# Starting the routed tiles before the dense pass has ended: five tiles planned from half of the counts

## The chip, the cores and the metric

The kernel runs on one core of a Trainium2 chip. The metric is the device time of one launch in microseconds. Five engines work side by side: PE (TensorE, matrix multiplication), DVE (VectorE), ACT (ScalarE), POOL (GpSimd) and SP (SyncE, here only an issuer of DMAs). Each runs its own instructions in order and waits on semaphores for the others.

## The reference

Three parts follow one another; the second and the third are mixtures of 8 experts over 3,072 tokens of width 384 with a hidden width of 1,024.

```python
# 1: linear attention with decay, 4 x 8 heads, 768 steps, width 48
state = alpha_t[:, None] * state + outer(k_t, v_t);  y_t = q_t @ state
# 2: dense mixture: every expert sees every token
P = exp(x @ w_gate - max); 8 rounds of row and column normalisation
x2 = sum_e P[:, e] * (relu(x @ w1[e]) @ w2[e])
# 3: routed mixture: each token goes to its two best experts
noisy = x2 @ w_gate + log1p(exp(x2 @ w_noise)) * noise
top2, weights = two largest of noisy, their softmax
out[t] = sum over the two experts e of weight * (relu(x2[t] @ w1[e]) @ w2[e])
```

## The kernel before, in words

Every product with expert weights is made of three fp32r matmuls (high part by high part, and the two mixed ones), so weights, tokens and hidden values are split: ACT or POOL writes a high part (`w_hi`, `x_hi`, `h_hi`, `xg_hi`), DVE or POOL the rest (`w_lo`, `x_lo`, `h_lo`, `xg_lo`). `up` (L1107) multiplies tokens by `w1` into the hidden banks `ps_h`, `down` (L1116) multiplies the hidden values by `w2` into `ps_o`.

**Dense part.** A unit is half an expert (512 hidden columns); there are 16. A dense step is one unit on 384 tokens, and 8 steps make a unit. In a step PE does 36 `up` matmuls in four groups and then 36 `down` matmuls in four groups; ACT and DVE split the hidden values between them. In the last unit (`routed_step`) a step also finishes 384 rows of `x2`, and routing of these rows trails behind: in step j, rows of step j-1 are turned (`turn_token`) and multiplied by the gates (`gate_token`), ACT computes softplus, and DVE picks two experts for step j-2 (`choose`), PE counts (`ranks`), DVE gives each choice a place in its expert's list (`give_places`), and POOL writes the places to a list in memory (the `slots` DMAs at L446, six for 384 tokens). SP stores the finished rows to `x2`.

**Between the parts.** After the last dense step the routing of steps 6 and 7 is still to do. Then the planner on DVE (L929 to L948) turns the eight counts into 31 tiles: each has an expert and a first slot. SP waits for all lists (`s_list`), loads the first tile's slots, POOL gathers its tokens, PE turns them (L1236), ACT and DVE split them.

**Routed part.** A tile is 256 list places of one expert. For each half of the expert PE does 36 `up` matmuls of 256 columns (L1107) and 24 `down` matmuls (L1116); in one half it also turns the next tile's tokens. ACT splits the next half's weights (`w_hi`, L634), splits hidden values (L651) and weights the outputs (`ys`, L662); DVE does `w_lo` (L954), `xg_lo` (L961), `h_lo` (L972). POOL gathers tokens two tiles ahead (`fetch`) and adds results to the output (`scatter`); SP loads weights into `raw2` (`prefetch`). Tile 0 is the exception: its weights go through `raw` and are split by POOL (L411, L417). Buffers `raw2`, `xg`, `xg_hi`, `xg_lo` and `ys` lie where `x_hi` and `x_lo` lay.

The order of work on every engine is the order of the program text; there is no scheduler.

Of the kernel before, what the change touches and what calls it, by code (L numbers as in the profile page):

```python
# [13 lines left out]
P = 128  # L14
# [27 lines left out]
SC = SLOTS // P  # L42
NB = 3
PRIMED = 1

# [16 lines left out]
def recurrence_and_experts(nc, qka, v, wts, w_route, w_noisy, noise, out):  # L62
# [4 lines left out]
    with ctx:  # L67
# [60 lines left out]
        count = sb("count", [P, 3, E])  # L128
# [7 lines left out]
        x_hi = sb("x_hi", [P, KD, N], FP32R, stack=inner)  # L136
        x_lo = sb("x_lo", [P, KD, N], FP32R, stack=inner)
        inner.close()
        raw2 = sb("raw2", [P, 2, W1C + W2C])
        slot_in = sb("slot_in", [P, 2, RS, 2])  # L140
        slot_out = sb("slot_out", [P, 2, RS, 2])
# [3 lines left out]
        ys = sb("ys", [P, 2, RS, DM])  # L145
# [58 lines left out]
        s_x2 = sem("x2_stored")  # L204
        s_zero = sem("padding_written")
        s_place = sem("places_ready")
        s_list = sem("slots_written")
# [8 lines left out]
        s_free = sem("outputs_free")  # L216
# [22 lines left out]
        def turn_half(tile):  # L239

            return 1 if isinstance(tile, int) and tile == 0 else 0
# [5 lines left out]
        def _(sp):  # L247
# [33 lines left out]
            with sp.Fori(1, E * 2 + 2) as u:  # L281
                sp.wait_ge(s_spl, 2 * u + PRIMED)
                sp.dma_start(raw[:], wts[u]).then_inc(s_raw, 16)
            for j in range(TS):
                sp.wait_ge(s_ac, SUB * ((2 * E - 1) * TS + j + 1) + PRIMED)
                sp.dma_start(x2[j * TW:(j + 1) * TW].rearrange("(s p) d -> p s d", p=P),
                             acc[:, SUB * j:SUB * (j + 1), :]).then_inc(s_x2, 16)
# [14 lines left out]
            sp.wait_ge(s_list, 32 * TT)  # L302
            load_slots(0, slot_in, 0, s_slot)
            load_slots(0, slot_out, 0, s_slo)
            sp.wait_ge(s_plan, 1)

            def prefetch(tile, p, last=False):

                expert, row = expert_of(tile + 1), first_slot(tile + 1)
                for half in range(2):  # L310
                    if isinstance(tile, int) and tile == 0:
                        sp.wait_ge(s_od, 2 * E * TS * FC + PRIMED)
                        sp.wait_ge(s_gat[0], 16 * RS)
                    else:
                        sp.wait_ge(s_wl, 2 * (2 * tile + half) + 2)
                    load_unit(expert, half)
                    if half == 0:
                        if not last:
                            sp.wait_ge(s_gt, RS * (tile + 1) + PRIMED)
                            load_slots(first_slot(tile + 2), slot_in, p, s_slot)  # L320
                        sp.wait_ge(s_free, tile + 2)
                        load_slots(row, slot_out, 1 - p, s_slo)

            load_slots(first_slot(1), slot_in, 1, s_slot)
            prefetch(0, 0)
            with sp.Fori(0, TILES // 2 - 1) as pair:
                for p in range(2):
                    prefetch(2 * pair + p + 1, 1 - p)
            prefetch(TILES - 2, 1, True)
            sp.wait_ge(s_add, 16 * RS * TILES)  # L330
            sp.wait_ge(s_x2, 16 * TS)
# [3 lines left out]
        def _(pool):  # L335
            pool.sem_inc(s_spl, PRIMED)
            pool.sem_inc(s_pr, PRIMED)
            pool.sem_inc(s_free, 2)
# [27 lines left out]
            def low_part(i, p):  # L366

                pool.wait_ge(s_xc, 2 * i + 2)
                pool.tensor_tensor(x_lo[:, :, bass.ts(i, P)], xT[:, p].rearrange("p (k t) -> p k t", k=KD),
                                   x_hi[:, :, bass.ts(i, P)].bitcast(FP32), ALU.subtract).then_inc(s_xs, 1)  # L370
# [10 lines left out]
            def batch(b, first, last):  # L381
                for c in range(C):
# [5 lines left out]
                    if not (first and c == 0):  # L388
                        low_part(i - 1, (c - 1) % 2)
# [40 lines left out]
            low_part(B * C - 1, (C - 1) % 2)  # L430
# [5 lines left out]
            split_unit(2 * E, 0)  # L436
# [3 lines left out]
            for t in range(TT):  # L440
                if t % SUB == 0:
                    if t == TT - 2 * SUB:
                        split_part(2 * E + 1, 1, 0)
                    pool.wait_ge(s_place, t // SUB + 1)
                for k in range(2):
                    pool.indirect_dma_start(slots, bass.IndirectOffsetOnAxis(ap=places[:, t, k:k + 1], axis=0),  # L446
                                            record[:, t, k, :], None).then_inc(s_list, 16)

            def scatter(tile, p, pair):

                pool.wait_ge(s_ys, RS * (tile + 1) + PRIMED)
                pool.wait_ge(s_slo[p], 16 * (pair + 1))
                pool.sem_inc(s_mark, 1)
# [3 lines left out]
                pool.wait_ge(s_add, 16 * RS * (tile + 1))  # L457
                pool.sem_inc(s_free, 1)

            def fetch(tile, p, pair):  # L460

                pool.wait_ge(s_gt, RS * (tile - 1) + PRIMED)
                pool.wait_ge(s_slot[p], 16 * (pair + 1))
                pool.sem_inc(s_mark, 1)
                for s in range(RS):
                    pool.indirect_dma_start(xg[:, p, s], None, x2,
                                            bass.IndirectOffsetOnAxis(ap=slot_in[:, p, s, 0:1].bitcast(INT32), axis=0))\
                        .then_inc(s_gat[p], 16)

            pool.wait_ge(s_x2, 16 * TS)  # L470
            pool.wait_ge(s_slot[0], 16)
            for s in range(RS):
                pool.indirect_dma_start(xg[:, 0, s], None, x2,
                                        bass.IndirectOffsetOnAxis(ap=slot_in[:, 0, s, 0:1].bitcast(INT32), axis=0))\
                    .then_inc(s_gat[0], 16)
            split_part(2 * E + 1, 1, 1)
            fetch(1, 1, 0)
            with pool.Fori(0, (TILES - 2) // 2) as pair:
                for p in range(2):
                    fetch(2 * pair + p + 2, p, pair + 1)  # L480
                    scatter(2 * pair + p, p, pair)
            fetch(TILES - 1, (TILES - 1) % 2, (TILES - 1) // 2)
            for tile in range(TILES - 3, TILES):
                scatter(tile, tile % 2, tile // 2)


        @block.scalar
        def _(act):
            for primed in (s_xr, s_lc, s_kr, s_ys):
                act.sem_inc(primed, PRIMED)  # L490
            act.sem_inc(s_wh, 4)

            def feed(i, p):

                act.wait_ge(s_xt, i + 1)
# [3 lines left out]
                act.activation(x_hi[:, :, bass.ts(i, P)],  # L499
# [27 lines left out]
            def batch(b, first, last):  # L527
                for c in range(C):
# [5 lines left out]
                    if not (first and c == 0):  # L534
                        feed(i - 1, 1 - p)
# [72 lines left out]
            feed(B * C - 1, (C - 1) % 2)  # L608
# [10 lines left out]
            routed_step(1)  # L619
            with act.Fori(2, TS) as j:  # L620
                routed_step(j)
            take_rows(TS - 1)
            for t in range(SUB):
                take_turned(TS - 1, t, ps_o[t])
            gap_exp(TS - 2)
            softplus(TS - 1)
            gap_exp(TS - 1)

            def high_weights(n, half, step, m):

                if m == 0:
                    act.wait_ge(s_raw2[half], 16 * step)
                    act.wait_ge(s_dn, FC * (n - 1) + PRIMED)
                act.activation(split[half][m][0][:], raw2[:, half, PARTS[m]], ACT.Copy).then_inc(s_wh, 1)  # L634

            def take_tokens(tile, p):
                for s in range(RS):
                    act.wait_ge(s_gt, RS * tile + s + 1 + PRIMED)
                    act.activation(xg_hi[:, p, :, s * P:(s + 1) * P],
                                   ps_turned[s][:, 0:DM].rearrange("p (k t) -> p k t", k=KD),  # L640
                                   ACT.Copy).then_inc(s_gh, 1)

            def run_step(tile, p, last):
                for half in range(2):
                    n = 2 * tile + half

                    more = not (last and half == 1) and not (isinstance(tile, int) and tile == half == 0)
                    for f in range(FC):
                        act.wait_ge(s_ph, n * FC + f + 1)
                        act.wait_ge(s_dn, n * FC + PRIMED)  # L650
                        act.activation(h_hi[:, f, 0:RW], ps_h[f][:, 0:RW], ACT.Relu).then_inc(s_rh, 1)  # L651
                    if more:
                        high_weights(n + 1, 1 - half, tile + half, 0)
                    if half == turn_half(tile) and not last:
# [3 lines left out]
                act.wait_ge(s_dn, 2 * FC * (tile + 1) + PRIMED)  # L658
                act.wait_ge(s_slo[p], 16 * (tile // 2 + 1))
                act.wait_ge(s_free, tile + 1)  # L660
                for s in range(RS):
                    act.activation(ys[:, p, s], ps_o[s][:, 0:DM], ACT.Copy,  # L662
                                   scale=slot_out[:, p, s, 1:2]).then_inc(s_ys, 1)

            take_tokens(0, 0)
            run_step(0, 0, False)
            run_step(1, 1, False)
# [7 lines left out]
        def _(dve):  # L675
            for primed in (s_st, s_ac, s_gl):
                dve.sem_inc(primed, PRIMED)
            dve.sem_inc(s_wl, 4)
# [200 lines left out]
            def give_places(j):  # L879

                at, AT = slice(0, SUB), bass.ds(j * SUB, SUB)
                dve.wait_ge(s_rank, j + 1)
                dve.scalar_tensor_tensor(tmp[:, 1, at], place[:, at], float(N),
# [17 lines left out]
            def routed_step(j):  # L901
# [8 lines left out]
                else:  # L910
                    low_hidden(j + LAST_UNIT)
                    if j == 1:
# [3 lines left out]
            for j in range(3):  # L916
                routed_step(j)
            done, routed = steps.base + steps.n, 25
            with dve.Fori(3, TS) as j:
                steps.at((j - 3) * routed + done)  # L920
                routed_step(j)
                assert steps.n == routed
            steps.at(done + (TS - 3) * routed)
            choose(TS - 2)
            take_logits(TS - 1)
            give_places(TS - 2)
            choose(TS - 1)
            give_places(TS - 1)
# [379 lines left out]
```

## Time and profile before

| | us |
|---|---|
| median of 3 runs (lowest, highest) | 2416.26 (2415.73, 2418.62) |
| the profiled execution | 2419.67 |
| its span, first to last instruction | 2417.9 |
| PE busy | 2346.0 (97%) |
| DVE, ACT, POOL busy | 1076.9, 720.0, 538.4 |
| mean granted TensorE clock | 0.986 |

A PE that is 97% busy leaves some 72 us of the span in which it does nothing. Most engines' idle time costs nothing, since PE sets the pace; what matters is where PE itself stands still, which instruction ends each such stretch, and whether the clock it is granted is then full (1.00) or half (0.50).

### The profile page before, as it was taken

To read this page: it belongs to the slowest core of one execution; us is meant where nothing else is said; L and a number is where in the kernel's file an instruction comes from. 1 tells how busy PE (TensorE), PEld (TensorE's weight loads), DVE (VectorE), ACT (ScalarE), POOL (GpSimd) and SP (SyncE) were. 2 spreads that over 40 slices of the span, in tenths; PEclk is the share of its full clock that TensorE was granted. 3 is DMA by queue.
4 is the path that set the end of the run, shared out by engine and by line. 5 is a ranking of instruction groups with operands and counts; after the bars stand their busy time and mean duration, and the time that the engine had idled before them with its cause. 6 is when DMAs were issued, how large, how long until landed. Compare 5 with 4: busy or idle time off the path is not lost.

```text
span 2417.9 us, 41960 instructions
## 1 busy us (share of the span) xinstructions
PE 2346.0 (97%) x14791; PEld 2341.0 (97%) x14791; DVE 1076.9 (45%) x1881; ACT 720.0 (30%) x1295; POOL 538.4 (22%) x353
## 2 busy tenths in 40 slices
PE   7999999999999999999999999999993999999998
PEld 7999999999999999999999999999993999999998
DVE  9962444333333333333323333323453666666664
ACT  5651111111111111111111111111441655555554
POOL 5662202012020120201202102021235232323222
PEclk9999999999999999999999999999995999999999
DMA  6561000000000000000000000000322677777774
GB/s 157 119 177 52 26 0 26 0 26 26 0 26 0 26 26 0 26 0 26 26 0 26 0 26 26 0 26 0 66 39 73 198 226 227 223 217 228 214 227 136
DMA packets 49058, 178.04 MB, mean 74 GB/s; under 512 B 15328, under 2 KB 33760, under 8 KB 39040
## 3 DMA queue, kind: packets, MB, share of 16 engines
q1 hardware_dynamic: 34592, 153.15, 20.5%
q0 software_dynamic: 14432, 24.44, 4.5%
q8 instruction: 21, 0.34, 0.1%
q14 instruction: 13, 0.11, 0.0%
HBM read 154.12 MB, written 23.45 MB: 73 GB/s over the span
## 4 chain that ended last, share of the span: by engine, by line
PE 95%; DVE 2%; DMA 1%; issue 1%; ACT 0%; POOL 0%; DVEq 0%; ACTq 0%; SPq 0%; POOLq 0%
PE bank L1116 44%; PE bank L1107 43%; PE bank L1028 2%; PE bank L1046 2%; PE bank L1236 1%; PE bank L1043 1%; PE bank L1056 1%; PE bank L1008 1%; PE bank L1017 1%; PE bank L1175 0%; DMA slots<-record,places 0%; PE bank L1169 0%; PE bank L1000 0%; ACT xrow L576 0%; DVE acc L784 0%
## 5 line engine op out<-in xcount | busy, mean ns | idle before, releaser
L1116 PE MATMUL bank<-w_hi,h_hi 128*128 128x384 f32 x2032 | 685.3, 337 | 2.8 <-issue 2.8
L1116 PE MATMUL bank<-w_lo,h_hi 128*128 128x384 f32 x2032 | 680.0, 335 | 0.0
L1116 PE MATMUL bank<-w_hi,h_lo 128*128 128x384 f32 x2032 | 679.3, 334 | 0.0
L564 ACT ACTIVATE h_hi<-bank 128x384 fp32r<-128x384 f32 x512 | 251.4, 491 | 1320.1 <-PE bank L1107 1320.0
L1107 PE MATMUL bank<-x_hi,w_hi 128*128 (+1 forms) x1536 | 516.3, 336 | 0.0
L1107 PE MATMUL bank<-x_lo,w_hi 128*128 (+1 forms) x1536 | 515.2, 335 | 0.0
L1107 PE MATMUL bank<-x_hi,w_lo 128*128 (+1 forms) x1536 | 515.2, 335 | 0.0
L773 DVE SCALAR_TENSOR_TENSOR h_lo<-bank,h_hi 128x384 fp32r<-128x384 f32 x512 | 284.4, 557 | 381.8 <-ACT h_hi L564 368.9
L784 DVE SCALAR_TENSOR_TENSOR acc<-bank,route,acc 128x384 f32 (+1 forms) x336 | 186.7, 611 | 573.6 <-PE bank L1116 573.3
L411 POOL TENSOR_TENSOR w_hi<-raw,zero 128x1536 fp32r<-128x1536 f32 x36 | 99.1, 2753 | 1307.1 <-PE bank L1116 1300.2
L1116 PEld LDWEIGHTS bank<-w_hi,h_hi 128*128 128x128 f32 x2032 | 381.8, 188 | 3.4 <-issue 3.3
L1116 PEld LDWEIGHTS bank<-w_lo,h_hi 128*128 128x128 f32 x2032 | 381.8, 188 | 0.0
L1116 PEld LDWEIGHTS bank<-w_hi,h_lo 128*128 128x128 f32 x2032 | 381.4, 188 | 0.0
L1107 PEld LDWEIGHTS bank<-x_hi,w_hi 128*128 128x128 f32 x1536 | 288.9, 188 | 0.1
L1107 PEld LDWEIGHTS bank<-x_hi,w_lo 128*128 128x128 f32 x1536 | 288.8, 188 | 0.0
L1107 PEld LDWEIGHTS bank<-x_lo,w_hi 128*128 128x128 f32 x1536 | 288.7, 188 | 0.0
L954 DVE TENSOR_TENSOR w_lo<-raw,w_hi 128x1536 fp32r<-128x1536 f32 x120 | 208.0, 1754 | 57.2 <-ACT w_hi L634 57.2
L1107 PE MATMUL bank<-xg_hi,w_hi 128*128 128x256 f32 x744 | 210.9, 283 | 1.3 <-DVE xg_lo L961 1.3
L1107 PE MATMUL bank<-xg_hi,w_lo 128*128 128x256 f32 x744 | 210.8, 283 | 0.0
L1107 PE MATMUL bank<-xg_lo,w_hi 128*128 128x256 f32 x744 | 210.8, 283 | 0.0
L634 ACT ACTIVATE w_hi<-raw 128x1536 fp32r<-128x1536 f32 x120 | 175.4, 1488 | 0.0
L972 DVE SCALAR_TENSOR_TENSOR h_lo<-bank,h_hi 128x256 fp32r<-128x256 f32 x248 | 105.3, 424 | 148.1 <-ACT h_hi L651 148.1
(155 smaller groups left out, 2013.3 us busy)
## 6 DMA issues: line engine op xcount, KB each, us to landing
raw<-wts SPq DMA_DIRECT2D x78, 1536.0 KB, 7.1
qka_sb<-qka SPq DMA_DIRECT2D x48, 290.2 KB, 5.0
out_dram<-zrow SPq DMA_DIRECT2D x1, 5376.0 KB, 17.5
v_sb<-v SPq DMA_DIRECT2D x24, 192.0 KB, 2.5
x<-acc SPq DMA_DIRECT2D x8, 576.0 KB, 8.5
xg<-x,slot_in POOLq DMA_INDIRECT x62, 6.1
out_dram<-ys,slot_out POOLq DMA_INDIRECT x62, 6.8
x<-zrow SPq DMA_DIRECT2D x1, 768.0 KB, 18.5
```

Of the source, the lines that this page charges most:

```text
L411: pool.tensor_tensor(hi[:], raw[:, PARTS[m]], zero[:].to_broadcast([P, (W1C, W2C)[m]]), ALU.add).then_inc(s_pool, 1)
L564: act.activation(h_hi[:, f], ps_h[f][:, 0:TW], ACT.Relu).then_inc(s_hh, 1)
L634: act.activation(split[half][m][0][:], raw2[:, half, PARTS[m]], ACT.Copy).then_inc(s_wh, 1)
L773: dve.scalar_tensor_tensor(h_lo[:, f], ps_h[f][:, 0:TW], 0.0, h_hi[:, f].bitcast(FP32), ALU.max, ALU.subtract).then_inc(s_hl, 1)
L784: dve.scalar_tensor_tensor(acc[:, t], ps_o[s][:, 0:DM], route[:, t, bass.ds(e, 1)], acc[:, t], ALU.mult, ALU.add).then_inc(s_ac, 1)
L954: dve.tensor_tensor(lo[:], raw2[:, half, PARTS[m]], hi[:].bitcast(FP32), ALU.subtract).then_inc(s_wl, 1)
L972: dve.scalar_tensor_tensor(h_lo[:, f, 0:RW], ps_h[f][:, 0:RW], 0.0, h_hi[:, f, 0:RW].bitcast(FP32), ALU.max, ALU.subtract).then_inc(s_rl, 1)
L1008: mm = pe.matmul(ps_small[:, 0:width], xT[:, p, k * P:(k + 1) * P], w[:, k], start=(k == 0), stop=(k == KD - 1))
L1028: mm = pe.matmul(ps_scores[p][r][:, g * P:(g + 1) * P], k_dec[:, n, g], q_one[:, n, r, g], start=True, stop=True)
L1046: mm = pe.matmul(ps_y[:, head], probs[:, p, r, g], v_sb[:, n, head], start=(c == 0), stop=(c == 0 or r == 1))
L1107: mm = pe.matmul(ps_h[f][:, 0:width], w, x, start=(n == 0), stop=(n == len(todo) - 1))
L1116: mm = pe.matmul(ps_o[s][:, 0:DM], hx, w, start=(first and n == 0), stop=(last and n == 2))
```

## The change

Routing of the rows of dense steps 0 to 3 is complete during step 5. The changed kernel counts there (`ranks` also sums the totals at step 3), and `plan_early` makes tiles out of blocks of 256 that are already full in these four steps: at least five exist whatever the routing. Tiles 0 to 4 are these; `plan_rest` makes the other 26 once all counts are known. While tiles 0 and 1 are multiplied, the rows of steps 6 and 7 are still routed, on the same engines, in an order written out by hand. Tile 0 gets its weights as the others do, through `raw2`, split by ACT and DVE.

`x_hi` and `x_lo` now lie step by step ([P, 8, 3, 384] in place of [P, 3, 3072]), so that `raw2` and `xg` may be written while later steps still read theirs; a filler of 8 words keeps `x_hi` at a multiple of 64 bytes. SP loads slot lists ahead of weights, POOL scatters before it fetches, and no longer waits for its own scatter in place.

```diff
+KNOWN = 4
+EARLY = 5
-        x_hi = sb("x_hi", [P, KD, N], FP32R, stack=inner)
+        sb("fill", [P, FILL])
+        x_hi = sb("x_hi", [P, TS, KD, TW], FP32R, stack=inner)
...
 SP:
-            sp.wait_ge(s_list, 32 * TT)
-            load_slots(0, slot_in, 0, s_slot)
+            for j in range(TS - 2):
+                store_rows(j)
+            sp.wait_ge(s_plan, 1)
+            expert = [expert_of(tile) for tile in range(2)]
+            row = [first_slot(tile) for tile in range(2)]
+            sp.wait_ge(s_list[0], 32 * SUB * KNOWN)
+            load_slots(row[0], slot_in, 0, s_slot)
+            load_slots(row[1], slot_in, 1, s_slot)
+            load_slots(row[0], slot_out, 0, s_slo)
+            for half in range(2):
+                sp.wait_ge(s_hd, (LAST_UNIT + RAW2_STEPS[half]) * FC)
+                load_unit(expert[0], half)
+            store_rows(TS - 2)
+            prefetch_half(0, 0, 0, expert[1], row[1])
+            store_rows(TS - 1)
+            prefetch_half(0, 0, 1, expert[1], row[1])
...
 POOL:
-            split_unit(2 * E, 0)
+            for j in range(KNOWN):
+                list_slots(j)
+            fetch(0, 0, 0)
+            list_slots(KNOWN)
+            fetch(1, 1, 0)
+            list_slots(KNOWN + 1)
+            fetch(2, 0, 1)
+            list_slots(KNOWN + 2)
+            scatter(0, 0, 0)
+            fetch(3, 1, 1)
+            list_slots(KNOWN + 3)
+            scatter(1, 1, 0)
+            fetch(4, 0, 2)
...
 ACT, after routed_step(7):
+            high_weights(0, 0, 0, 0)
+            high_weights(0, 0, 0, 1)
+            high_weights(1, 1, 0, 0)
             take_tokens(0, 0)
+            take_rows(TS - 1)
+            high_hidden(0)
+            high_weights(1, 1, 0, 1)
+            for t in range(SUB):
+                take_turned(TS - 1, t)
+            high_hidden(1)
+            high_weights(2, 0, 1, 0)
+            gap_exp(TS - 2)
+            softplus(TS - 1)
+            take_tokens(1, 1)
+            high_weights(2, 0, 1, 1)
+            weigh(0, 0)
+            high_hidden(2)
+            take_tokens(2, 0)
+            high_weights(3, 1, 1, 0)
+            high_weights(3, 1, 1, 1)
+            high_hidden(3)
...
 DVE, in the last dense step and after it:
+            take_logits(TS - 2)
+            low_weights(0, 0, 0)
+            low_weights(0, 0, 1)
+            give_places(TS - 3)
+            low_tokens(0, 0)
+            add_weighted(E - 1, TS - 1, last)
+            low_weights(1, 1, 0)
+            low_hidden2(0)
+            low_weights(1, 1, 1)
+            choose(TS - 2)
+            low_hidden2(1)
+            take_logits(TS - 1)
+            low_weights(2, 0, 0)
+            give_places(TS - 2)
+            low_tokens(1, 1)
+            low_weights(2, 0, 1)
+            low_hidden2(2)
+            low_tokens(2, 0)
+            low_weights(3, 1, 0)
+            low_weights(3, 1, 1)
+            choose(TS - 1)
+            low_hidden2(3)
+            low_weights(4, 0, 0)
+            give_places(TS - 1)
+            plan_rest()
...
 PE, after routed_step(7), which turns tile 0 ahead of its last down group:
+            up_half(0, 0, 0)
+            for f in range(FC):
+                down_half(0, 0, f)
+                if f > 0:
+                    gate_token(TS - 1, f - 1)
+                if f < SUB:
+                    turn_token(TS - 1, f)
+            up_half(0, 0, 1)
+            for f in range(FC):
+                down_half(0, 1, f)
+                if f == 1:
+                    ranks(TS - 2)
+                if f == 2:
+                    turn_gathered(1, 1, 0)
```

**DVE, from the planner to the first tiles, before.** The planner's last steps (`meta`, `plan`) stand ahead of everything of the routed part; `xg_lo` is the first tile's tokens, `h_lo` hidden values.

```order
L945 TENSOR_SCALAR meta<-meta 128x31
L946 SCALAR_TENSOR_TENSOR meta<-meta 128x31
L947 TENSOR_SCALAR plan<-meta 128x31
L948 TENSOR_SCALAR plan<-meta 128x31
L961 TENSOR_TENSOR xg_lo<-bank,xg_hi 128x3x128 x2
L972 SCALAR_TENSOR_TENSOR h_lo<-bank,h_hi 128x256 x8
L954 TENSOR_TENSOR w_lo<-raw,w_hi 128x1536
```

**DVE, the end of the last dense step, after.** The rows from L986 are the end of `give_places(5)`; `acc` is the last dense accumulation.

```order
L986 COPY record<-col 128x3
L987 TENSOR_TENSOR record<-col 128x3
L1058 TENSOR_TENSOR xg_lo<-bank,xg_hi 128x3x128 x2
L871 SCALAR_TENSOR_TENSOR acc<-bank,route,acc 128x384 x3
L1050 TENSOR_TENSOR w_lo<-raw,w_hi 128x1536
L1065 SCALAR_TENSOR_TENSOR h_lo<-bank,h_hi 128x256 x4
L1050 TENSOR_TENSOR w_lo<-raw,w_hi 128x1536
L942 SCALAR_TENSOR_TENSOR tmp<-logits,tmp 128x24
```

Token and weight splitting of tile 0 has moved ahead of the last dense accumulation, and `choose` (from L942) now stands between the hidden values of two tile halves.

**ACT, after the last dense step, before:** `xrow` and `xT` belong to the routing of step 7, `col` and `tmp` to the exponentials, each with a table load.

```order
L576 ACTIVATE xrow<-acc 128x1152
L583 ACTIVATE xT<-bank 128x384 x3
L595 ACT_TABLE_LOAD
L595 ACTIVATE col<-col 128x3
L588 ACTIVATE tmp<-tmp 128x24
L590 ACT_TABLE_LOAD
L590 ACTIVATE tmp<-tmp,one 128x24
```

**ACT, the same work and what stands around it, after:**

```order
L701 ACTIVATE h_hi<-bank 128x256 x4
L685 ACTIVATE w_hi<-raw 128x1536
L651 ACT_TABLE_LOAD
L651 ACTIVATE col<-col 128x3
L644 ACTIVATE tmp<-tmp 128x24
L646 ACT_TABLE_LOAD
L646 ACTIVATE tmp<-tmp,one 128x24
L691 ACTIVATE xg_hi<-bank 128x3x128 x2
L685 ACTIVATE w_hi<-raw 128x1536
L709 ACTIVATE ys<-bank,slot_out 128x384 x2
```

The two table loads now stand between the hidden values of tile 0 and the tokens of tile 1 (`xg_hi`).

## Rows read from the trace of the kernel before

**Rows 1.** Windows: length, busy us (count) of each engine, PEclk, DMA share, GB/s

```profile
1808.38:1859.78 51.40, 9.79 (x44) 9.19 (x44) 22.86 (x83) 8.41 (x13) 29.38 (x24) 0.53 0.15 29
1890.00:2100.00 210.00, 210.00 (x1502) 210.00 (x1501) 132.87 (x168) 123.10 (x191) 62.21 (x48) 1.00 0.73 225
```

**Rows 2.** The chain that ended last, around the change: start us, us, what

```profile
1800.01 0.57 PE bank L1175 x6
1800.59 0.37 PE bank L1169 x3
...
1805.12 3.26 PE bank L1116 x18
...
1838.22 11.83 DMA slots<-record,places
...
1859.78 5.82 PE bank L1107 x36
...
1883.29 0.66 PE bank L1236 x6
...
1896.60 4.31 PE bank L1107 x36
...
1914.22 4.31 PE bank L1107 x36
```

**Rows 3.** Groups by line and form: count, busy us, mean ns, idle before

```profile
L954 DVE TENSOR_TENSOR w_lo<-raw,w_hi 128x1536 fp32r<-128x1536 f32 x120 | 208.0, 1754 | 57.2 <-ACT w_hi L634 57.2
L634 ACT ACTIVATE w_hi<-raw 128x1536 fp32r<-128x1536 f32 x120 | 175.4, 1488 | 0.0
L972 DVE SCALAR_TENSOR_TENSOR h_lo<-bank,h_hi 128x256 fp32r<-128x256 f32 x248 | 105.3, 424 | 148.1 <-ACT h_hi L651 148.1
L961 DVE TENSOR_TENSOR xg_lo<-bank,xg_hi 128x384 fp32r<-128x384 f32 x62 | 31.6, 549 | 22.8 <-ACT xg_hi L639 22.7
L639 ACT ACTIVATE xg_hi<-bank 128x384 fp32r<-128x384 f32 x62 | 26.8, 486 | 30.6 <-PE bank L1236 30.5
L590 ACT ACT_TABLE_LOAD x8 | 10.3, 1283 | 0.1
```

**Rows 4.** Timeline of DVE, last dense step: start us, us, instruction

```profile
1794.44 0.17 DVE L855 SCALAR_TENSOR_TENSOR tmp<-logits,tmp 128x24 f32<-128x24 f32 x1
...
1798.24 0.57 DVE L876 TENSOR_TENSOR seen<-seen,tmp 128x8 f32<-128x8 f32 x3
...
1805.15 0.18 DVE L883 SCALAR_TENSOR_TENSOR tmp<-tmp,bank 128x24 f32<-128x24 f32 x1 [1.59 <-PE bank L1185]
...
1806.96 0.17 DVE L898 TENSOR_TENSOR record<-col 128x3 f32 x1
```

**Rows 5.** Timeline of ACT: its last instruction of dense step 7

```profile
1805.13 0.31 ACT L590 ACTIVATE tmp<-tmp,one 128x24 f32<-128x24 f32 x1
```

**Rows 6.** Timeline: the planner's first and last instruction

```profile
1831.89 0.28 DVE L932 TENSOR_TENSOR steps_of<-count,steps_of 128x96 f32<-128x96 f32 x1
...
1835.58 0.18 DVE L948 TENSOR_SCALAR plan<-meta 128x31 int32<-128x31 f32 x1
```

**Rows 7.** Windows of half a us (columns as in rows 1): the clock falls, rises

```profile
1811.00:1811.50 0.50, 0.00 (x0) 0.00 (x0) 0.40 (x3) 0.50 (x1) 0.25 (x1) 0.95 0.55 209
...
1862.50:1863.00 0.50, 0.50 (x5) 0.50 (x5) 0.42 (x1) 0.00 (x0) 0.50 (x1) 0.85 1.13 348
```

**Rows 8.** POOL's timeline: last list DMA of dense step 3

```profile
1780.69 0.96 POOL L446 DMA_INDIRECT slots<-record,places  x1 [0.30 <-issue]
```

**Rows 9.** The list's DMAs by tile: duration of an issue; time to landing

```profile
L446 POOL DMA_INDIRECT slots<-record,places x48: 952/958/1164, 1725.3 to 1838.2; - x48
...
DMA to landing us min/median/max: 1.6/6.9/13.3
```

**Rows 10.** DMA issues: KB each, median us to landing

```profile
raw<-wts SPq DMA_DIRECT2D x78, 1536.0 KB, 7.1
...
xg<-x,slot_in POOLq DMA_INDIRECT x62, 6.1
```

More of the change, by code:

```diff
@@ L617, in _ @@
             hidden(1, LAST_UNIT + 1)
[L619 to L627, printed above, removed]
             def high_weights(n, half, step, m):
                 if m == 0:
-                    act.wait_ge(s_raw2[half], 16 * step)
-                    act.wait_ge(s_dn, FC * (n - 1) + PRIMED)
+                    act.wait_ge(s_raw2[half], 16 * step + 16)
+                    if isinstance(n, int) and n < 2:
+                        act.wait_ge(s_hd, (LAST_UNIT + n * TS) * FC)
+                    else:
+                        act.wait_ge(s_dn, FC * (n - 1) + PRIMED)
+                if isinstance(n, int) and n < 2:
+                    act.wait_ge(s_od, (LAST_UNIT + n * TS * m) * FC + PRIMED)
                 act.activation(split[half][m][0][:], raw2[:, half, PARTS[m]], ACT.Copy).then_inc(s_wh, 1)
             def take_tokens(tile, p):
+                turned = early_turned(tile)
                 for s in range(RS):
@@ L645, in run_step @@
                     n = 2 * tile + half
[L647 to L651, printed above, removed]
+                    more = not (last and half == 1)
+                    high_hidden(n)
                     if more:
                         high_weights(n + 1, 1 - half, tile + half, 0)
-                    if half == turn_half(tile) and not last:
+                    if half == 0 and not last:
                         take_tokens(tile + 1, 1 - p)
@@ L911, in routed_step @@
                     low_hidden(j + LAST_UNIT)
-                    if j == 1:
+                    if isinstance(j, int) and j == 1:
                         take_logits(0)
                 add_weighted(E - 1, j, j + LAST_UNIT)
[L916 to L922, printed above, removed]
@@ L1235, in turn_gathered, with up_half @@
                     for k in range(KD):
-                        mm = pe.transpose(ps_turned[s][:, k * P:(k + 1) * P], xg[:, p, s, k * P:(k + 1) * P],
+                        mm = pe.transpose(turned[s][:, k * P:(k + 1) * P], xg[:, p, s, k * P:(k + 1) * P],
                                           ident[:])
                     mm.then_inc(s_gt, 1)
+            def up_half(tile, p, half):
+                n = 2 * tile + half
+                w1, w2 = matrices(half)
+                pe.wait_ge(s_wl, 2 * n + 1)
+                ready = tile + 1 if isinstance(tile, int) and (tile, half) == (1, 1) else tile
+                pe.wait_ge(s_gl, RS * (ready + 1) + PRIMED)
+                for f in range(FC):
+                    up(f, *w1, lambda k: xg_hi[:, p, k], lambda k: xg_lo[:, p, k], RW).then_inc(s_ph, 1)
@@ new lines, in down_half @@
+            def down_half(tile, half, f):
+                n = 2 * tile + half
+                w1, w2 = matrices(half)
+                if f == 0:
+                    pe.wait_ge(s_wl, 2 * n + 2)
+                    if half == 0:
+                        if isinstance(tile, int) and tile == 0:
+                            pe.wait_ge(s_ac, DENSE_DONE * SUB + PRIMED)
+                        else:
+                            pe.wait_ge(s_ys, RS * tile + PRIMED)
+                pe.wait_ge(s_rl, n * FC + f + 1)
+                down(f, *w2, half == 0 and f == 0, half == 1 and f == FC - 1, RS).then_inc(s_dn, 1)
@@ L1252, in run_step @@
-                    if half == turn_half(tile) and not last:
-                        turn_gathered(tile + 1, 1 - p, (tile + 1) // 2)
-                    pe.wait_ge(split_sem, split_before + 2)
-                    if half == 0:
-                        pe.wait_ge(s_ys, RS * tile + PRIMED)
-                    for f in range(FC):
-                        pe.wait_ge(s_rl, n * FC + f + 1)
-                        down(f, *w2, half == 0 and f == 0, half == 1 and f == FC - 1, RS).then_inc(s_dn, 1)
@@ L1261, in _ @@
-            turn_gathered(0, 0, 0)
-            run_step(0, 0, False)
-            run_step(1, 1, False)
+                    up_half(tile, p, half)
+                    if half == 0 and not last:
+                        turn_gathered(tile + 1, 1 - p, (tile + 1) // 2)
+                    for f in range(FC):
+                        down_half(tile, half, f)
+            for j in range(TS):
+                routed_step(j)
+            up_half(0, 0, 0)
+            for f in range(FC):
+                down_half(0, 0, f)
[3 more added lines that the diff above has]
+                    turn_token(TS - 1, f)
```

322 lines of the change are left out of this document (184 added, 138 removed).

## The prediction

> **What bounds the kernel now.** I read the page's busy shares first (PE at 97%, all others under half), then the windows, to find where PE stands still. Inside the routed part it never does: 210.00 busy us in a window of 210 [rows 1]. Between the last dense `down` and the first routed `up` it does: of 51.40 us it works 9.79, at half clock for nearly all of it, mean 0.53 [rows 1]. The chain of waits says what fills this stretch: the last dense group ends at 1805.12 + 3.26 = 1808.38, then come the routing of steps 6 and 7, the planner, the last list DMA with 11.83 us to its landing, slots, gather, and the first `up` begins at 1859.78 [rows 2]. It takes 5.82 us where a later one takes 4.31, since the clock is only granted in full again at about 1862.7 [rows 2, 7]. So the change works on one stretch of some 51 us plus 1.5 us, and everything else is PE at its own pace.
>
> The routed tile in steady state is 1914.22 - 1896.60 = 17.62 us: two `up` halves of 4.31, a turn of 0.66, and so two `down` halves of 4.17 each [rows 2].
>
> **The change part by part.** I lay the engines' new order out with these durations and compare when tile 3 starts: 1914.22 before, 105.84 us after the last dense `down`.
>
> PE's own work in that stretch, after: three tiles, 52.9; the turn of tile 0, 0.66; routing of 768 rows, now between matmuls at full clock: three turns of 0.37 and three gates of 0.57 for step 7, and about 0.6 for two rankings, 3.4 in all [rows 2]. Sum 57.0. Were nothing to wait, the gain would be 105.8 - 57.0 = 48.8 us.
>
> First, is tile 0's input there? Places of step 3 are in the list by 1780.69 plus at most 13.3, so 1794.0; the median landing would give 1788 [rows 8, 9]. SP then loads slots and both weight units. The early planner (14 small DVE steps; 13 took 1831.89 to 1835.76 before [rows 6], so 4.2 us) stands right behind step 5, beside the `up` groups of step 6, which need nothing of DVE; it is over well before the list lands. Cost 0, bound 1 if DVE's next `h_lo` came late. Slots cost about 2 us, a unit 7.1, two back to back about 11; a gather 6.1 after its issue [rows 10]: weights at about 1802.5 and 1806.5, tokens at about 1803.5. ACT is free for them at 1805.44 [rows 5], PE turns tile 0 at 1806.7. Margin 2 to 3 us; no cost taken, bounds 0 and 8.
>
> From there each wait of PE is a queue on ACT and DVE, with `w_hi` 1.49, `w_lo` 1.75, `xg_hi` 0.49, `xg_lo` 0.55, `h_lo` 0.42, a table load 1.28 [rows 3], `choose` 1794.44 to 1798.81 = 4.4, `give_places` 1805.15 to 1807.13 = 2.0 [rows 4]:
>
> 1. Before tile 0. ACT: first `w_hi` at 1806.9. DVE behind it: two `w_lo`, 1810.4; `give_places(5)`, 1812.4; two `xg_lo`, 1813.6. PE was free at 1808.38 + 0.66 = 1809.0. Wait 4.7. It is longer than the idle time after which the clock fell before (1808.38 to about 1811.45, 3.1 [rows 2, 7]), so I charge the slow start of 1.5 as well: `up` ends at 1819.5.
> 2. Before tile 1. Tile 0 keeps PE to 1835.9 (7.0, 4.3 and 5.1 more). The last hidden values reach DVE at 1831.6 and the logits at 1832.0; ACT needs exponential, table, logarithm (with the first table in front, 3.3) to 1836.2, only then two `xg_hi`, and DVE two `xg_lo`: 1837.8. Wait 1.9.
> 3. Before tile 1's second half. Tile 2 is turned by 1844.9; two `xg_hi`, `w_hi`, `w_lo` follow in a row: 1849.2, PE free at 1847.0. Wait 2.2. In the steady tile the split of a half's weights comes before that half; here it comes behind the tokens of tile 2.
> 4. Before its `down`. DVE has the second `w_lo` to 1850.8, then the whole of `choose(7)` to 1855.2, then `h_lo`: 1855.8. PE has ended `up` at 1853.5. Wait 2.3.
> 5. In tile 2, before the first `down`. DVE: four `h_lo` to 1857.0, `w_lo` 1858.8, `give_places(7)` 1861.1, then 16 planner steps, 5.2 (the 13 before took 3.9 [rows 6]; I put the three more at 0.44 each) to 1866.3, `w_lo`, `h_lo`: 1868.6. PE stands since 1865.4. Wait 3.2. After it DVE is level within a half tile.
>
> Waits 14.3, slow clock 1.5, sum with the work 72.8; gain 105.8 - 72.8 = 33.0. The waits' sum may be 5 too small (a hand-over of 0.2 to 0.3 us at each of some 20 places) or too large by as much where small steps overlap; the clock may fall twice (3.0) or never (0).
>
> What else moves. x by steps, on 64 bytes: both layouts start there, counted from the sizes of the buffers declared ahead, and PE reads 384 words in a row either way: 0. POOL's split of unit 16 went: PE waited for none of it, 0; its splits after step 7 go as well, inside the stretch counted. SP loading slot lists first and POOL scattering before it fetches: in the steady tile PE has no idle time to lose [rows 1], so 0, unless something gets later: behind SP's new wait for the scatter stand the output slots and the next unit. End of the kernel: the same last scatter, 0.
>
> The profiled execution took 2419.67; less 33.0 it is 2386.7. It lies 3.4 above the median of the runs, which gives 2383.3 for a median after.
>
> **A rule of the Trainium skill against the change.** DVE works on weights in the same microseconds in which POOL now issues lists and gathers. Row first: the 48 list issues took 952 to 1164 ns, most with DVE at work on small tiles [rows 9]; none had to wait long, but 1,536-word subtractions hardly lay beside them. The Trainium skill, SBUF — State Buffer, "SBUF: two separate sides", says that a GpSimd-issued DMA can starve since its descriptors can't be written while DVE holds the shared port pair. By it, tile 1's tokens would come later by one subtraction for each issue that it holds.
>
> By rows alone, as a mechanism of this kernel: an issue that meets a `w_lo` would wait up to 1.75 us [rows 3]. The six issues of list 4 and the two of tile 1's gather follow one another from about 1798 to 1808.4, and land by 1820 at the latest, 13 before they are turned at 1833.6. Four `w_lo` (7 us) in front would still be free; all eight held (14 us) and the six of list 5 ahead of tile 2's gather held as well (10.5) would cost some 10 us, 2393.
>
> **The rivals.**
> A, the waits hide. ACT and DVE overlap more than I lay out, and PE loses under 5 us: gain 41 to 49, 2367 to 2375. For it: the steady tile, which has no wait [rows 1]. Against: `choose` and the planner are chains, each step waiting for the last.
> B, tile 0 is late. Lists, gather or weights arrive after 1806.7 and 1810; SP's order puts weights behind the list's landing. Two of these transfers at their worst, together with the store of step 6, cost some 8 us: 2391, up to 2399. Against: margins of 2 to 3 us.
> C, starved issues, as above, 2393.
> D, slower than before. The dense `up` matmuls read x from other places: 128 steps times 36 are 4,608 of them; 33.0 / 4,608 = 7.2 ns each eats the gain, 12 ns give 2383 + 55 = 2438. Against: `down` matmuls and routed `up` read planes 1,536 and 1,024 bytes apart already, and the routed `up` takes 4.31 / 36 = 120 ns a matmul for 256 columns [rows 2].
> E, the early tiles are planned but start no earlier, since some wait still needs all counts: 2416. I find none before tile 5.
>
> **How the numbers follow.** Forecast 0.62 (own range 2376 to 2391), A 0.12, B 0.15, C 0.03, D 0.06, E 0.02. Faster by over 0.2% (4.8 us, about what a measurement of this kernel can tell) 0.92; within it 0.02; slower 0.06. The range leaves out half of A, the end of B, D and E: 2371 to 2398.
>
> **What would show it.** Right: five idle times of PE between 1808 and 1870, of about 4.7, 1.9, 2.2, 2.3 and 3.2 us, ended by `xg_lo`, `xg_lo`, `w_lo`, `h_lo`, `h_lo`; half clock only after the first, perhaps the fifth; tile 3 starting about 33 us earlier; dense spacing and 17.62 us a tile unchanged. Wrong: an idle time ended by a gather or by `w_hi` waiting on a DMA (B, C), dense matmuls with another mean (D), idle time of PE within later tiles, or half clock through all of tiles 0 to 2, which would cost up to 20 us more.

## The result, and the profile after

| | before | after |
|---|---|---|
| median of 4 runs each | 2416.15 us (2415.73 to 2418.62) | 2400.77 us (2398.71 to 2402.34) |
| profiled execution | 2419.67 us | 2398.71 us |
| its span | 2417.9 us | 2396.9 us |
| mean granted clock | 0.986 | 0.996 |

The ratio of the medians is 0.9934, 95% interval 0.9922 to 0.9946: 15.4 us faster. The prediction said 2383.3 with a range to 2398.0, and the median lies above it. The profiled executions are 21.0 us apart where 33.0 were predicted. The rest of the miss, 5.5 us, is in where the two profiled executions lie among their runs: that of before 3.5 above its median, that of after 2.1 below.

The page of the kernel after, in its parts 1, 2, 5 and 6:

```profile
PE 2355.5 (98%) x14793; PEld 2349.3 (98%) x14793; DVE 1074.8 (45%) x1903; ACT 724.8 (30%) x1299; POOL 534.0 (22%) x345
...
PE   7999999999999999999999999999998899999998
...
L1241 PE MATMUL bank<-x_hi,w_hi 128*128 (+1 forms) x1536 | 520.7, 339 | 0.0
...
raw<-wts SPq DMA_DIRECT2D x78, 1536.0 KB, 7.2
```

The hole of 51.40 us [rows 1] has shrunk to two slices with an 8. The two other lines look harmless, and both hide a cause: the dense `up` matmul has a mean of 339 ns where it was 336 (L1107 before), and the median landing of a weight unit says nothing of its worst.

The chain that ended last (start us, us, what), from the last step's end to tile 4's first `up`:

```profile
1809.86 0.59 PE bank L1312 x6
...
1817.81 20.64 DMA raw<-wts
1838.46 1.49 ACT w_hi L685
...
1847.33 15.85 DMA raw<-wts
1863.20 1.50 ACT w_hi L685
1864.72 1.76 DVE w_lo L1050
...
1875.51 7.21 PE bank L1250 x24
1882.73 4.28 PE bank L1241 x36
1887.00 4.21 PE bank L1250 x24
1891.23 1.49 ACT w_hi L685
1892.74 1.77 DVE w_lo L1050
1894.65 6.08 PE bank L1241 x36
...
1914.04 4.27 PE bank L1241 x36
```

Tile 4 begins at 1914.04. Before, tile 3 began at 1914.22 [rows 2], and tile 4 a tile of 17.62 later, at 1931.84: 17.8 us gained by here. Two transfers of a weight unit stand in the chain with 20.64 and 15.85 us; rows 10 had a median of 7.1. A third late one, issued at 1875.32, stands behind the split of 1891.23, which the chain puts down to PE. Its time to landing:

```profile
DMA to landing us min/median/max: 15.9/15.9/15.9
```

That is 1891.2.

PE's timeline, the six places where it stood still between the last dense step and tile 3 (in brackets the idle us before the instruction, and what ended it):

```profile
1820.45 0.55 PE L1241 MATMUL bank<-xg_hi,w_hi 128*128 128x256 f32 x1 [4.09 <-DVE xg_lo L1058]
...
1844.79 0.36 PE L1241 MATMUL bank<-xg_hi,w_hi 128*128 128x256 f32 x1 [1.65 <-DVE xg_lo L1058]
...
1855.89 0.39 PE L1241 MATMUL bank<-xg_hi,w_hi 128*128 128x256 f32 x1 [1.71 <-DVE w_lo L1050]
...
1862.21 0.41 PE L1250 MATMUL bank<-w_hi,h_hi 128*128 128x384 f32 x1 [1.78 <-DVE h_lo L1065]
...
1875.51 0.69 PE L1250 MATMUL bank<-w_hi,h_hi 128*128 128x384 f32 x1 [3.15 <-DVE h_lo L1065]
...
1894.65 0.38 PE L1241 MATMUL bank<-xg_hi,w_hi 128*128 128x256 f32 x1 [3.45 <-DVE w_lo L1050]
```

The first five are the five waits of the forecast, each ended by the instruction it named. The sixth was not forecast. Behind it, behind the first and behind the fifth the clock fell. The windows of the three groups that follow them (columns as in rows 1):

```profile
1820.45:1826.35 5.90, 5.90 (x37) 5.90 (x38) 4.30 (x7) 2.20 (x4) 4.68 (x5) 0.74 0.82 102
1875.51:1882.72 7.21, 7.21 (x26) 7.21 (x27) 5.20 (x7) 0.12 (x1) 5.73 (x4) 0.58 0.89 114
1894.65:1900.73 6.08, 6.08 (x38) 6.08 (x39) 2.79 (x4) 1.52 (x4) 3.89 (x3) 0.72 0.50 150
```

A mean of 0.58 to 0.74 is a stretch at 1.2 GHz that rises to 2.4 within it. At full clock these groups take 4.28, 4.20 and 4.28 us, so the falls cost 1.6 + 3.0 + 1.8 = 6.4 us.

### The profile page after: what moved, and what is told of

It is laid out like the page before. It is cut to its first block, busy times and chain, and to the rows that moved or that the text cites. A ratio compares the mean times of both kernels' runs of the same rounds, so it can differ in the third digit from the quotient of the medians.

```text
span 2396.9 us, 41571 instructions
## 1 busy us (share of the span) xinstructions
PE 2355.5 (98%) x14793; PEld 2349.3 (98%) x14793; DVE 1074.8 (45%) x1903; ACT 724.8 (30%) x1299; POOL 534.0 (22%) x345
## 4 chain that ended last, share of the span: by engine, by line
PE 95%; DMA 2%; DVE 1%; ACT 1%; issue 0%; POOLq 0%; POOL 0%; DVEq 0%; ACTq 0%; SPq 0%
PE bank L1250 44%; PE bank L1241 43%; PE bank L1162 2%; PE bank L1180 2%; DMA raw<-wts 2%; PE bank L1177 1%; PE bank L1360 1%; PE bank L1190 1%; PE bank L1142 1%; PE bank L1151 1%; PE bank L1312 1%; PE bank L1306 0%; DVE w_lo L1050 0%; ACT xrow L632 0%; PE bank L1134 0%
## 5 line engine op out<-in xcount | busy, mean ns | idle before, releaser
L452 POOL TENSOR_TENSOR w_hi<-raw,zero 128x1536 fp32r<-128x1536 f32 x32 | 88.0, 2749 | 1231.6 <-PE bank L1250 1224.9
L1050 DVE TENSOR_TENSOR w_lo<-raw,w_hi 128x1536 fp32r<-128x1536 f32 x124 | 214.9, 1753 | 65.6 <-ACT w_hi L685 64.6
L685 ACT ACTIVATE w_hi<-raw 128x1536 fp32r<-128x1536 f32 x124 | 180.8, 1484 | 6.4 <-PE bank L1250 3.8
```

The lines of the kernel that those rows point to most:

```text
L452: pool.tensor_tensor(hi[:], raw[:, PARTS[m]], zero[:].to_broadcast([P, (W1C, W2C)[m]]), ALU.add).then_inc(s_pool, 1)
L1050: dve.tensor_tensor(lo[:], raw2[:, half, PARTS[m]], hi[:].bitcast(FP32), ALU.subtract).then_inc(s_wl, 1)
```

## The experiments

Three questions: why the dense `up` got slower (L, the layout by steps, or B, the base address); what holds the weight units up (Q, the slot lists' small writes); and what of the waits is DVE's order. The kernel before was run again beside them, 7 times each: median 2416.32 (2413.99 to 2418.65) beside experiments 1, 2, 3 and 6, and 2417.79 (2416.92 to 2420.53) beside 4, 5, 7 and 8. Starting bytes are counted from the sizes of the buffers declared ahead; no trace shows them.

**1. The layout alone.** before, with x kept as [step, plane, column], first word where it was:

```diff
-        x_hi = sb("x_hi", [P, KD, N], FP32R, stack=inner)
+        x_hi = sb("x_hi", [P, TS, KD, TW], FP32R, stack=inner)
```

> The kernel before with one part of the change: x_hi and x_lo laid out step by step, at the same base address as before. In the changed kernel 36 dense up matmuls take 6.34 us, 6.25 before, over 128 steps 11.5 us. Theory L (the layout does it): 6.34 us here, time 2427. Theory B (the base address, 192 bytes higher, does it): 6.25 us, time 2416.

Measured 2415.40 us (one run), span 2413.6.

**2. The address alone.** before, old layout, x 192 bytes higher:

```diff
+        sb("shift", [P, 48], stack=inner)
         x_hi = sb("x_hi", [P, KD, N], FP32R, stack=inner)
```

> The kernel before with x_hi and x_lo 192 bytes higher, old layout. Theory B: 36 dense ups take 6.34 us, time 2427. Theory L: 6.25 us, time 2416.

Measured 2427.44 us (one run), span 2425.6. The chain inside the dense part, of the first kernel (L1116 is its `up`, L1125 its `down`):

```profile
405.85 6.24 PE bank L1116 x36
412.09 6.25 PE bank L1125 x36
```

and of the second (L1108 is `up`, L1117 `down`):

```profile
400.75 6.24 PE bank L1117 x36
406.99 6.34 PE bank L1108 x36
```

The layout changes nothing that can be seen in one run (0.9 us below its before, inside the spread of the runs of before). The address costs 0.09 to 0.10 us on each group of 36, in `up` and not in `down`. Over 128 steps that is some 12 us; the run came out 11.1 above its before. x starts at byte 152000 of a partition before and at 152192 after, and that accounts for the whole of the slower dense `up`.

**3. After, with x 320 bytes higher**, so that it begins at 152512, which is 152000 plus 512:

```diff
-FILL = 8
+FILL = 88
```

> The changed kernel with a filler of 88 words in place of 8, which gives x_hi the remainder by 512 bytes that it had before. Theory B: 36 dense ups take 6.25 us, time 11.5 us below the changed kernel, 2389. Theory L: 6.34 us, 2401.

Measured 2377.98 us (2374.62 to 2383.52), ratio 0.9852 (0.9835 to 0.9868), span 2372.9. Dense `up` is back at 6.25, as expected; but the gain over after is 22.8 and not 11.5, since the filler moves the routed tokens too, and their `up` is faster than in either kernel. The chain, tiles 3 and 4:

```profile
1893.04 4.08 PE bank L1241 x36
1897.12 4.17 PE bank L1250 x24
```

4.08 where after has 4.28 and before 4.31. Sixty-two such groups at 0.20 make 12.4 us, with the dense 11.5 it is 23.9, about the 22.8. Not all of the stretch got better: three weight loads in its chain took 18.16, 14.84 and 15.55 us, and the sixth wait is 4.56 us instead of 3.45.

**4. The routed tokens alone.** before, with xg and what is declared behind it 448 bytes higher (xg_hi from 182784 to 183232), x unmoved:

```diff
+        sb("shift", [P, 112])
         xg = sb("xg", [P, 2, RS, DM])
```

> The kernel before with xg, xg_hi, xg_lo and ys 448 bytes higher, so that the routed tokens have the remainder by 512 at which 36 routed ups took 4.09 us instead of 4.31. Theory B: 62 half tiles gain 0.22 us each, 13.8 us, time 2402.5. Rival (the faster routed ups of that run come from the changed order): 4.31 and 2416.

Measured 2402.75 us (2401.97 to 2406.49), ratio 0.9941 (0.9925 to 0.9958), span 2400.6. Two rows of its chain:

```profile
1952.61 4.08 PE bank L1108 x36
```

448 empty bytes in the kernel before are worth 15.0 us against the runs of before beside them, as much as the whole change (15.4), with nothing of its planner and its order in it.

Experiments 3 and 4 have the dense and the routed tokens at the same remainders by 512 bytes. Experiment 3 lies 38.3 us below the runs of before beside it, experiment 4 15.0. As an estimate from these two, the planner and the new order by themselves are worth 23.3 us. The 15.4 of the result is this gain less what the places cost it.

**5. The effect by itself.** A kernel of `up` groups only, 36 matmuls each of one width, with tokens (`x`) and weights (`w`) starting at chosen bytes:

```diff
+SWEEP = [(384, a, 0) for a in range(0, 512, 32)] + [(384, a, b) for b in (64, 192, 448) for a in range(0, 512, 64)] \
+    + [(256, a, 0) for a in range(0, 512, 32)] + [(256, a, b) for b in (64, 448) for a in range(0, 512, 64)] \
```

> Leaves out the whole computation (its output is zeros) and only runs groups of 36 up matmuls on PE with nothing beside them, the tokens at addresses with every remainder by 512 bytes in steps of 32, weights at a remainder of 0, 64, 192 or 448, for 384 and for 256 columns. Theory B (the place of the tokens in SBUF sets a fixed part of a matmul): 384 columns take 173.3 ns at 448 and 176.0 at 128, and 256 columns 119.7 at 0, 118.8 at 128, 113.5 at 448, as in the kernels. Rival (other engines' or the DMAs' accesses at the changed places do it): one duration at all remainders.

Its chain, weights at 0 and 384 columns, tokens at 32, 96 and 128:

```profile
45.82 6.32 PE bank L68 x36
...
58.52 6.44 PE bank L68 x36
...
64.99 6.42 PE bank L68 x36
```

and 256 columns, tokens at 0, 32, 64, 96 and 128:

```profile
294.78 4.40 PE bank L68 x36
299.21 4.29 PE bank L68 x36
303.52 4.16 PE bank L68 x36
307.72 4.39 PE bank L68 x36
312.14 4.36 PE bank L68 x36
```

Nothing but PE works while these groups run, at clock 1.000, so no other engine and no transfer makes the difference. Below 512 bytes, at 384 columns only 96 and 128 are slow; at 256 columns only 64 and 192 are fast (4.16 and 4.17), and both patterns come again 256 bytes further. (The very first group, tokens at 0 and 384 columns, took 7.86 us; the cause is open, and the group at 256 took 6.32.) With the weights at 64 the slow places for 384 columns are 192 and 448, and the fast ones for 256 columns 0 and 256 (116 ns a matmul); with the weights at 448 no place tried at 256 columns is fast (120 to 122). So it is the place of both operands together.

The remainder by 256 or by 512 isn't the whole rule, though. The last groups have tokens at 512 and beyond, weights at 0. At 1472, which is 448 more than a multiple of 512, for 384 and for 256 columns:

```profile
459.64 6.44 PE bank L68 x36
...
496.45 4.32 PE bank L68 x36
```

At 448 these took 6.33 and 4.17. At 1984, the same remainder again, they took 6.44 and 4.32; at 960, 6.37 and 4.19. What else decides is open.

The kernels, with their weights at 0, keep the order that the places below 512 show: x at 192 beyond a multiple of 256 before, 128 after, 192 in experiment 3 (6.24, 6.34 and 6.24; here 6.33, 6.42 and 6.33); xg_hi at 0, 128 and 192 (4.31, 4.28 and 4.08; here 4.39, 4.36 and 4.17). Every group is about 0.08 us longer here than in the kernels. "A multiple of 64 bytes", as the change has it, doesn't decide it: 64, 128 and 192 differ, and before was at one too.

**6. Without the late lists.** after, without the list DMAs of steps 4 to 7:

```diff
-                for t in range(j * SUB, (j + 1) * SUB):
+                for t in range(j * SUB, (j + 1) * SUB if j < KNOWN else j * SUB):
```

SP's wait for these lists ahead of tile 5's slots goes with them.

> The changed kernel without the list DMAs of dense steps 4 to 7 (24 DMAs of 128 eight-byte entries; the later tiles then process padding). In the changed kernel two weight loads beside these lists take 20.6 and 15.9 us to land, against 7.2 median. Theory Q (the list's small writes hold up the weight loads): all weight loads land in 7 to 9 us, ACT does not wait for them, the waits of PE before tile 2's first down and before tile 3 shrink by 2.3 and 3.4 us, with the slow clock after them: 5 to 9 us less, 2392 to 2396. Rival (weight loads beside one another and beside gathers do it): landings stay over 12 us and the time at 2400.

Measured 2393.68 us (one run), 7.1 below after's median and 5.0 below its profiled run, which was the fastest of four; span 2391.9. How long the weight units took to land in it:

```profile
DMA to landing us min/median/max: 6.3/7.0/13.4
```

and in after:

```profile
DMA to landing us min/median/max: 6.3/7.2/20.6
```

PE's waits for `w_lo` over the whole kernel (us in total, times, longest) in it:

```profile
PE bank L1240 <- DVE w_lo L1049: 1.7, 1, 1.7
```

and in after:

```profile
PE bank L1241 <- DVE w_lo L1050: 5.2, 2, 3.5
```

The sixth wait is gone and the fifth is 1.80 instead of 3.15. The 13.4 is the second of tile 0's two units, issued one behind the other at 1801; of the loads issued from 1805 to 1900 the slowest took 7.9 us here and 20.6 in after. The split that starts at 1891.23 in after starts at 1887.15 here, while PE is still in the same `down`, so it was the load that it had waited for. Those loads, then, were late because of the lists. The gain in time is not the lists' whole worth, nor is it free of the clock: it fell three times here too, behind the first wait (an `up` of 7.14 us, 5.90 in after), behind the fourth and behind the fifth, each of the last two 1.80 us long. In after's windows the DMA engines are busy and carry little:

```profile
1815.00:1838.00 23.00, 18.91 (x134) 18.47 (x133) 16.27 (x47) 9.39 (x17) 7.16 (x6) 0.93 1.05 134
...
1847.00:1863.00 16.00, 12.51 (x91) 11.98 (x89) 10.91 (x33) 6.30 (x11) 8.46 (x7) 1.00 0.92 136
```

A share of 0.92 to 1.05 at 134 and 136 GB/s; steady tiles had 0.73 at 225 [rows 1]. The Trainium skill, DMA: Bandwidth & Descriptors, section "Queues, rings and completion order", says that each DMA engine takes turns between the queues that have work for it, a packet at a time. The late loads agree with it (20.64 us against 7.1); that the turns are what delays them no run here shows by itself.

**7. DVE's order.** Experiment 3, with tile 0's tokens ahead of `give_places(5)`, and the planner of the later tiles half a tile later:

```diff
-            give_places(TS - 3)
             low_tokens(0, 0)
+            give_places(TS - 3)
...
             give_places(TS - 1)
+            low_weights(4, 0, 1)
+            low_hidden2(4)
+            low_weights(5, 1, 0)
+            low_tokens(3, 1)
+            low_weights(5, 1, 1)
             plan_rest()
```

> The changed kernel with the filler of 88 words, DVE splitting tile 0's tokens ahead of the places of step 5, and the planner of the other tiles moved from ahead of tile 2 to ahead of its second half's hidden values. My theory of DVE's queue: PE's wait before tile 0 falls from 4.5 by 2.0 us, the wait before tile 2's first down (2.3, and 1.8 of slow clock after it) goes, one of about 1 us comes in its second half; list 7 is unchanged. Together 4 to 5 us below 2378, 2373.5. Rival (ACT or the DMAs bound these waits): within 1 us of 2378.

Measured 2374.54 us (2371.56 to 2376.49), ratio 0.9823 (0.9807 to 0.9839), span 2369.8: the fastest of all, 43.3 us below the runs of before beside it. Three of its waits, in PE's timeline:

```profile
1807.63 0.36 PE L1249 MATMUL bank<-xg_hi,w_hi 128*128 128x256 f32 x1 [2.31 <-DVE xg_lo L1058]
...
1834.06 0.55 PE L1249 MATMUL bank<-xg_hi,w_hi 128*128 128x256 f32 x1 [4.28 <-DVE xg_lo L1058]
...
1884.93 0.87 PE L1368 MATMUL bank<-ident,xg 128*128 128x128 f32 x6 [1.73 <-DMA xg<-x,slot_in]
```

Before tile 0 PE waits 2.31 where it waited 4.45 in experiment 3, and the clock stays up (that `up` is 4.3 us, not 5.93). But 2.9 us come back before tile 1, where 4.28 follows 1.42, and there the clock falls (7.13 for the `up`). The chain there begins with a weight load:

```profile
1806.74 20.97 DMA raw<-wts
```

It lands at 1827.71, and ACT's split starts at 1827.73. In experiment 3 that split starts at 1827.80, and tile 1 at 1834.21 against 1834.06 here. So the time won before tile 0 could not reach tile 1: what the expectation had as its rival, the loads, bounds this wait. A new wait of 1.04 us for `h_lo` stands behind tile 0's first `up`. The wait before tile 2's first `down` went, as expected; the one in its second half is 2.50 us and not about 1, without a fall of the clock. In place of the sixth wait stands one for a gather, since the planner that sets the gather's row is later. The seven waits add up to 15.5 us, the six of experiment 3 to 16.4. The spans differ by 3.1 us and the medians by 3.4, where 4 to 5 were expected; the intervals of the two ratios overlap in a sliver, so the size of this gain is not settled.

**8. Keeping PE busy.** after, with 24 small transposes ahead of tile 0's `up`:

```diff
+            for i in range(24):
+                pe.transpose(ps_h[3][:, 0:P], ident[:], ident[:])
             up_half(0, 0, 0)
```

> The changed kernel with 24 small transposes of PE into an unused bank in the wait before tile 0. If the slow clock after the wait costs 1.5 us, the first up takes 4.5 us and not 5.9, clock 1.00 from 1816 to 1826, and the rest comes 1.5 us earlier (2399). Rival: the fillers delay the first up, or the clock falls all the same: 2401.

Measured 2407.29 us (one run), span 2405.5, 6.5 above after's median; the runs of before beside it stood 1.5 higher. Windows over the transposes, the rest of the wait and the `up`:

```profile
1819.00:1821.70 2.70, 2.70 (x25) 2.52 (x23) 2.53 (x11) 0.00 (x0) 0.00 (x0) 1.00 1.52 71
1821.70:1825.20 3.50, 0.06 (x1) 0.02 (x1) 1.36 (x5) 2.24 (x3) 2.35 (x3) 0.97 0.80 59
1825.20:1831.10 5.90, 5.89 (x37) 5.90 (x38) 4.32 (x7) 2.21 (x4) 4.29 (x4) 0.73 0.87 177
```

The transposes held the clock while they ran, but they ran at the front of the wait, and 3.46 us of idle time were left behind them: the `up` took 5.93 all the same. No gain. Nor is this run like after but for the transposes. Its dense part lies 2.8 us later from the start (332.51 against 329.74). The unit for tile 0's second half took 18.87 us to land:

```profile
1822.15 1.48 ACT L685 ACTIVATE w_hi<-raw 128x1536 fp32r<-128x1536 f32 x1 [3.85 <-DMA raw<-wts]
```

ACT's program has this split ahead of tile 0's tokens, so the tokens came 2.1 us later than in after, and the wait, transposes included, was 6.16 us and not 4.09. The sixth wait was 5.75 us instead of 3.45. It doesn't show that filling a wait to its end would be in vain; that wasn't tried.

## Why the prediction missed

The forecast was right in direction and in its picture of the stretch, and failed in three terms. By the estimate behind experiment 4, the planner and the new order are worth 23.3 us where 33.0 were forecast; the other 8 us of the miss are in the places of the operands. By its own steps, profiled execution against profiled execution:

- **"x by steps, on 64 bytes: 0"** failed, +11.5 us. The argument was that both places are such multiples and that `down` and routed `up` read distant planes already. Rival D had the right effect (dense matmuls with another mean) with the wrong cause and size: 2.7 ns a matmul (6.34 - 6.25 over 36), not 7.2, from the base address and not from the layout (experiments 1, 2, 5). It was among the rivals as something that decides the sign; as a term of the sum, with a bound, it would have been the largest one. Against it the dense part lay 4.1 us better for other reasons: a step near its start begins 1.9 us earlier (329.74 against 331.61), and PE waits less for `xrow` in the last unit (0.04 a step instead of 0.41). The 1.9 are not shown to come from the change: in experiment 1, which has none of its order, the same step also begins 2.0 us earlier than in before, and in experiment 8, which has all of it, 2.8 later than in after. Net, the last dense `down` ends 7.4 us later, tile 0's turn ahead of it left out, and not at the same time.
- **Weights at 7.1 us a unit** failed. The loads took 20.64 and 15.85 beside the lists. Forecast and weighed was that lists and gathers might be late (B and C); that the lists would hold up the weight loads was not. It gives the sixth wait of 3.45 us and, by experiment 6, 1.35 of the fifth (3.15 - 1.80).
- **Slow clock 1.5** was too small. It fell three times, 6.4 us. The bound "twice" (3.0) had taken 1.5 for each fall; the fall inside tile 2's `down` alone cost 3.0. It can't be read off the length of the wait: behind 3.15 it fell, behind 2.31 and 2.50 in experiment 7 it didn't, and in experiment 6 it fell behind a wait of 1.80 (5.99 us for a `down` of 4.20).
- **The five waits** came as laid out, at 4.09, 1.65, 1.71, 1.78 and 3.15 us against 4.7, 1.9, 2.2, 2.3 and 3.2: 12.4 for 14.3. The first four bear out the queues of DVE and ACT as worked off, instruction by instruction. That the fifth agrees (3.15 for 3.2) is luck in part: without the late load it is 1.80, so DVE's queue was laid out 1.4 too long there and the lists filled it up. Tile 0's margin held in after: rival B didn't come. It is thin, though. In experiment 3 ACT waited 2.24 us and in experiment 8 3.85 us for a weight load ahead of tile 0's tokens.
- **PE's own work**, 57.0, was 1.5 short; these are not assigned to a step.
- **Steady tiles** gained 0.03 us each (17.59 for 17.62), and the end 2.5 (last matmul to the end of the span 8.5 instead of 11.0), both taken at 0. The end is 8.5 to 8.9 us in every kernel with the new order and 11.0 to 11.2 in every one without it; the cause is open.
- **Rival C** exists in small. POOL's timeline has list issues of 0.96 us, and this one, beside a `w_lo` from 1821.79 to 1823.54:

```profile
1822.05 2.32 POOL L485 DMA_INDIRECT slots<-record,places  x1 [0.30 <-issue]
```

It and two more issues, one of a list and one of a gather, took 2.22 to 2.44 us, 1.3 to 1.5 longer than most. No wait of PE ends on them. The Trainium skill, SBUF — State Buffer, "SBUF: two separate sides", says that a DVE operation with two inputs in SBUF can hold the port pair it shares with GpSimd, for its whole length, against a GpSimd operation that reads SBUF. The trace agrees: `w_lo` has two such inputs, and the three long issues each began beside one and ended 0.83 to 0.88 us behind its end.

The account: dense part +7.4; stretch from there to tile 3's start 78.9 for 72.8, +6.1 (waits +1.5, clock +3.1, work +1.5); tile 3's slow `up` +1.8; steady tiles -0.8; end -2.5. Sum +12.0, which is 2398.7 for 2386.7.

The range was too narrow on the upper side: it took rival D's mechanism as all or nothing. The trace of before had a hint, though no more, since the two differ in width and count as well: routed `up` took 4.31 and `down` 4.17 [rows 2] for the same 9,216 columns.

## What to carry to other kernels

Any edit that moves a buffer which PE reads can move the matmul's time, whatever else it does. Before judging a change by its time, compare the mean of one matmul in parts that it does not touch, and try a few base addresses in steps of 32 or 64 bytes: here one constant gave 22.8 us, more than the whole change had given (15.4). And when small indirect writes are moved beside large loads, look at the longest landings, not the median, and keep what the next group needs ahead of such a load on every engine's program.

## What the runs showed of the chip

- A chain of fp32r matmuls took 173.3 or 176.1 ns each at 384 columns (6.24 and 6.34 over 36), and 113.3 to 119.7 at 256 (4.08 and 4.31 over 36), by where tokens and weights begin. In experiment 5 the pattern repeated after 256 bytes for tokens below 512, but tokens at 1472 and 1984 were slow (6.44 and 4.32 a group) where 448 was fast (6.33 and 4.17). The rule and the cause inside the chip stay open.
- While 128-row indirect writes of slot lists ran, loads of 1536 KB on another queue took up to 21.0 us instead of 7.1 (20.64, 15.85 and 15.9 in after, up to 18.4 in experiment 3, 20.97 in experiment 7); without these lists the slowest of the same stretch took 7.9 (experiment 6).
- The clock fell behind a wait of 1.80 us in one kernel (experiment 6) and stayed up behind 2.31 and 2.50 in another (experiment 7).
